# Clustered attention with two mixer blocks: weighted sums of unsplit fp32 probabilities in two column groups, similarities in four, and a new order of steps

### What is the reference?

```python
# q, k, v: (2, 8, 768, 64), fp32; centroids: (8, 16, 64)
q_assign = argmax(einsum('bhsd,hcd->bhsc', q_n, c_n))      # _n: divided by its norm
k_assign = argmax(einsum('bhsd,hcd->bhsc', k_n, c_n))
scores = where(q_assign[..., :, None] == k_assign[..., None, :], scale * q @ k.T, -1e9)
attn = exp(scores - max(scores)); attn = attn / (sum(attn) + 1e-9)
x = attn @ v                                               # (2, 768, 512) after merging heads
x = _moe_ref(x, ...)     # token mixer 768 -> 256 -> 768, channel mixer 512 -> 1536 -> 512
x = _moe2_ref(x, ...)    # theta = x @ w_theta; cos and sin waves; two 768 x 768 token products; channel product
```

### Which lines change?

The transposed probabilities are kept as one fp32 tile `pt` instead of an fp32r high and low part; ScalarE copies the first three key tiles and VectorE the last three. v is loaded as it is and not split. A weighted sum is six fp32 products with 64 stationary columns: even key tiles write partitions 0 to 63 of the PSUM bank, odd ones partitions 64 to 127. ScalarE copies the odd half out, VectorE adds the two into `o_t`, where both heads of the pair lie side by side, so that one set of three transposes serves two heads. The similarities are computed with the centroids stationary (32 columns, four groups of output partitions, 384 moving columns each), copied out by ScalarE and transposed back. The order of the steps of each engine is written out anew, GpSimd no longer splits v or writes x, and VectorE writes x with the division.

```diff
-                v_s = sb(a1, "v_s", [P, 2, NT, 2, D], F32R)
+                v_s = sb(a1, "v_s", [P, 2, NT, D], F32)
                 prob = sb(a1, "prob", [P, 2, S], F32)
-                pt_hi = sb(a1, "pt_hi", [P, 2, NT, HS], F32R)
-                pt_lo = sb(a1, "pt_lo", [P, 2, NT, HS], F32R)
-                onehot = sb(a1, "onehot", [P, NT, 2, 2, 2 * C], BF16)
+                pt = sb(a1, "pt", [P, 2, NT, HS], F32)
+                onehot = sb(a1, "onehot", [P, HT, 2, 2, 2, 2 * C], BF16)
...
+        DEN = [s // HT % 2 * NT + s % HT * 2 + s // NT for s in range(12)]
...
+            def centroids_of(p, first=False):
+                if not first:
+                    pool.wait_ge(s_cen_t, 4)
+                    pool.wait_ge(s_sim_pe, p - 1)
+                pool.tensor_tensor(cen_p[:], cen_t[:].rearrange("p b c -> p (b c)")[:, bass.ds(p * 2 * C, 2 * C)],
+                                   one[:].broadcast_to([P, 2 * C]), ALU.mult).then_inc(s_cen_p, 1)
...
-            def split_v(p, j, first=False):
-                pool.wait_ge(s_raw_v, 16 * p + 16)
-                if not first:
-                    pool.wait_ge(s_pv, 4 * p - 2 + 2 * j)
-                src = raw_v[:, :, j * D:(j + 1) * D]
-                rounded(v_s[:, j, :, 0, :], src, [P, NT, D]).then_inc(s_v_hi, 1)
-                pool.wait_ge(s_v_hi, 2 * p + j + 1)
-                pool.tensor_tensor(v_s[:, j, :, 1, :], src, v_s[:, j, :, 0, :],
-                                   ALU.subtract).then_inc(s_v_split, 1)
-
-            def x_out(p, j, half, n):
-
-                pool.wait_ge(s_x_bank, n + 1)
-                pool.wait_ge(s_rden, 2 * p + j + 1)
-                pool.tensor_tensor(x_tok[:, bass.ds(p * NT + half * HT, HT), j * D:(j + 1) * D], o_sum[:, half, :, :],
-                                   rden[:, j, half * HT:half * HT + HT].unsqueeze(2).broadcast_to([P, HT, D]),
...
-            def sims(p, side, src=raw, bank=7, first=False):
-
-                if side == 0 and not first:
-                    pe.wait_ge(s_oh_rows, p)
-                    pe.wait_ge(s_cen_t, 4)
-                    pe.wait_ge(s_qk_c, p)
-                groups = ps[:, bank, 0:24 * C].rearrange("p (t j s c) -> p t j s c", t=NT, j=2, s=2)
-                centroids = cen_t[:].rearrange("p b c -> p (b c)")[:, bass.ds(p * 2 * C, 2 * C)]
+            def sims_first(side, bank):
+
+                groups = ps[:, bank, 0:24 * C].rearrange("p (t h s j c) -> p t h s j c", t=HT, s=2, h=2, j=2)
                 for t in range(NT):
-                    mm = pe.matmul(groups[:, t, :, side, :], src[:, side, t * P:(t + 1) * P],
-                                   centroids.rearrange("p (j c) -> p j c", j=2), start=True, stop=True)
...
+            def sims(p):
+
+                pe.wait_ge(s_oh_rows, p)
+                pe.wait_ge(s_cen_p, p)
+                pe.wait_ge(s_qk_c, p)
+                for side in range(2):
+                    for half in range(2):
+                        r = (2 * half + side) * 2 * C
+                        mm = pe.matmul(ps[r:r + 2 * C, 7, 0:HS], cen_p[:], raw[:, side, half * HS:(half + 1) * HS],
+                                       start=True, stop=True)
+                mm.then_inc(s_sim_pe, 1)
+
+            def sims_transpose(p):
+
+                pe.wait_ge(s_sim_rows, p)
+                for t in range(HT):
+                    mm = pe.transpose(ps[:, 7, t * P:(t + 1) * P], sim_rows[:, t * P:(t + 1) * P], ident[:])
+                mm.then_inc(s_sims, 1)
...
+            def transposed(p, u, s, first_of_all=False):
+
+                g = 12 * p + s
+                pe.wait_ge(s_exp, g + 1)
+                if not first_of_all:
+                    pe.wait_ge(s_pt[u], g)
                 for i in range(HT):
                     mm = pe.transpose(ps[:, 4 + u, i * P:(i + 1) * P],
-                                      prob[:, slot, (HT * u + i) * P:(HT * u + i + 1) * P], ident[:])
-                mm.then_inc(s_pt, 1)
-
-            def weighted_v(j, half, part):
-
-                for t in range(HT * part, HT * part + HT):
-                    va = v_s[:, j, t, :, :].rearrange("p a d -> p (a d)")
-                    pe.matmul(ps[:, 6, 0:HS], va, pt_lo[:, half, t, :], start=(t == 0), stop=False)
-                    mm = pe.matmul(ps[:, 6, 0:HS], va, pt_hi[:, half, t, :], start=False, stop=(t == NT - 1))
-                if part == 1:
-                    mm.then_inc(s_pv, 1)
-
-            def o_transpose():
+                                      prob[:, s % 2, (HT * u + i) * P:(HT * u + i + 1) * P], ident[:])
+                mm.then_inc(s_pt_pe[u], 1)
...
+            def weighted_v(p, j, half, first_of_all=False):
+
+                n = 4 * p + 2 * j + half
+                pe.wait_ge(s_v[j], 16 * p + 16)
+                pe.wait_ge(s_pt[0], 3 * n + 3)
+                pe.wait_ge(s_pt[1], 3 * n + 3)
+                if j == 0 and half == 0:
+                    if not first_of_all:
+                        pe.wait_ge(s_x, 2 * p)
+                elif j == 1 and half == 1:
+                    pe.wait_ge(s_x, 2 * p + 1)
+                else:
+                    pe.wait_ge(s_ot, n)
+                for t in range(0, NT, 2):
+                    pe.matmul(ps[0:D, 6, 0:HS], v_s[:, j, t, :], pt[:, half, t, :], start=(t == 0), stop=(t == NT - 2))
+                    mm = pe.matmul(ps[D:P, 6, 0:HS], v_s[:, j, t + 1, :], pt[:, half, t + 1, :],
+                                   start=(t == 0), stop=(t == NT - 2))
+                mm.then_inc(s_pv, 1)
...
+            def o_transpose(p, half):
+                pe.wait_ge(s_ot, 4 * p + 2 + half + 1)
                 for i in range(HT):
-                    mm = pe.transpose(ps[:, 6, i * P:(i + 1) * P], o_t[:, i * P:(i + 1) * P], ident[:])
+                    mm = pe.transpose(ps[:, 6, i * P:(i + 1) * P], o_t[:, half, i * P:(i + 1) * P], ident[:])
...
-                for s in range(12):
-                    j, t = s // NT, s % NT
-                    g = 12 * p + s
-                    n = 4 * p + 2 * j
-                    prev = not (first and j == 0)
-                    if t == 2 and prev:
-                        second_half_v(n, j, 1)
-                    if t == 5:
-                        first_half_v(p, n, j, 1, prev)
-                    if not (last and s >= 10):
-                        next_score(p, s + 2)
-                    if s == 3 and not last:
-                        sims(p + 1, 0)
-                    if t == 1 and prev:
-                        second_half_v(n, j, 0)
-                    if t == 4:
-                        first_half_v(p, n, j, 0, prev)
-                    pe.wait_ge(s_exp, g + 1)
-                    for u in range(2):
-                        if not (first and s == 0):
-                            pe.wait_ge(s_pt_lo, 2 * g + u - 1)
-                        transposes(g, s % 2, u)
-                    if s == 3 and not last:
-                        sims(p + 1, 1)
-                    if s == 7 and not last:
-                        pe.wait_ge(s_onehot, p + 3)
-                        oh_transpose()
-                    if (t == 2 and prev) or t == 5:
-                        pe.wait_ge(s_ot, n if t == 2 else n + 1)
-                        o_transpose()
+
+                next_score(p, 2)
+                transposed(p, 0, 0, first_of_all=first)
+                transposed(p, 1, 0, first_of_all=first)
+                if not first:
+                    weighted_v(p - 1, 1, 1)
+                if not last:
+                    sims(p + 1)
+                transposed(p, 1, 1)
+                next_score(p, 3)
+                transposed(p, 0, 1)
+                if not last:
+                    sims_transpose(p + 1)
+                next_score(p, 4)
+                transposed(p, 1, 2)
+                transposed(p, 0, 2)
+                if not first:
+                    o_transpose(p - 1, 1)
+                next_score(p, 5)
+                transposed(p, 0, 3)
+                transposed(p, 1, 3)
+                weighted_v(p, 0, 0, first_of_all=first)
+                next_score(p, 6)
+                transposed(p, 0, 4)
+                transposed(p, 1, 4)
+                next_score(p, 7)
+                transposed(p, 0, 5)
+                transposed(p, 1, 5)
+                next_score(p, 8)
+                transposed(p, 0, 6)
+                transposed(p, 1, 6)
+                next_score(p, 9)
+                transposed(p, 0, 7)
+                transposed(p, 1, 7)
+                weighted_v(p, 0, 1)
+                if not last:
+                    pe.wait_ge(s_onehot, p + 3)
+                    oh_transpose()
+                transposed(p, 1, 8)
+                next_score(p, 10)
+                transposed(p, 0, 8)
+                transposed(p, 1, 9)
+                next_score(p, 11)
+                weighted_v(p, 1, 0)
+                transposed(p, 0, 9)
+                if not last:
+                    next_score(p, 12)
```

(157 more changed lines are left out.)

### What does the profiler show before the change?

One profiled execution on the slowest core, in us unless ns is written; L12 is line 12 of the kernel. 1 busy time (PEld: TensorE's weight loads), 2 busy tenths in 40 slices (PEclk: granted clock), 3 DMA queues, 4 the chain that ended last, 5 costly groups with the idle time before them and its releaser, 6 DMA issues.

```text
span 668.9 us, 11359 instructions
## 1 busy us (share of the span) xinstructions
PE 662.2 (99%) x4071; PEld 638.4 (95%) x4071; DVE 381.4 (57%) x650; ACT 320.8 (48%) x619; POOL 192.0 (29%) x140
## 2 busy tenths in 40 slices
PE   8999999999999999999999999999999999999998
PEld 8899999999999998999999999999999999999997
DVE  5999898989999885552122122322388246561142
ACT  5787878878787885254102102202677135520010
POOL 5875455362525953025000000200244000060000
PEclk8999999999999999999999999999999999999999
DMA  5586545547464511104000000100431000000022
GB/s 218 103 199 186 132 96 127 151 90 184 82 165 94 129 48 48 48 1 141 17 1 1 1 0 0 47 0 1 142 95 52 12 1 2 0 1 1 1 94 95
DMA packets 16976, 46.92 MB, mean 70 GB/s; under 512 B 3024, under 2 KB 5072, under 8 KB 16944
## 3 DMA queue, kind: packets, MB, share of 16 engines
q1 hardware_dynamic: 16944, 46.48, 26.0%
HBM read 24.15 MB, written 3.15 MB: 41 GB/s over the span
## 4 chain that ended last, share of the span: by engine, by line
PE 98%; DVE 1%; ACT 1%; issue 0%; POOL 0%; POOLq 0%
PE ps L460 20%; PE ps L462 20%; PE ps L461 20%; PE ps L500 10%; PE ps L508 5%; PE ps L509 5%; PE ps L492 5%; PE ps L493 5%; PE ps L474 3%; PE ps L515 2%; PE ps L588 1%; PE ps L728 1%; PE ps L646 1%; PE ps L483 1%; DVE neg_max L1097 0%; DVE pt_lo L1133 0%
## 5 line engine op out<-in xcount | busy, mean ns | idle before, releaser
L801 ACT ACTIVATE pt_hi<-ps 128x384 fp32r<-128x384 f32 x192 | 85.0, 489 | 39.3 <-PE ps L500 38.4
L1133 DVE TENSOR_TENSOR pt_lo<-ps,pt_hi 128x384 fp32r<-128x384 f32 x192 | 97.3, 548 | 7.5 <-ACT pt_hi L801 6.2
L1097 DVE TENSOR_REDUCE neg_max<-ps 128x1 f32<-128x768 f32 x96 | 91.0, 949 | 17.5 <-PE ps L493 16.9
L920 ACT ACTIVATE g_s<-ps 128x384 fp32r<-128x384 f32 x48 | 23.6, 492 | 138.9 <-PE ps L462 138.9
L832 ACT ACTIVATE prob<-ps,neg_max 128x768 f32<-128x768 f32 x96 | 86.8, 904 | 5.7 <-DVE neg_max L1097 5.7
L462 PE MATMUL ps<-u_s,ch_s 128*128 128x384 f32 (+1 forms) x256 | 85.5, 334 | 0.0
L460 PE MATMUL ps<-u_s,ch_s 128*128 128x384 f32 (+1 forms) x256 | 85.5, 334 | 0.0
L461 PE MATMUL ps<-u_s,ch_s 128*128 128x384 f32 (+1 forms) x256 | 85.5, 334 | 0.0
L500 PE MATMUL ps<-ident,prob 128*128 128x128 f32 x576 | 82.3, 277 | 0.6 <-DVE pt_lo L1133 0.5
L500 PEld LDWEIGHTS ps<-ident,prob 128*128 128x128 f32 x576 | 66.6, 142 | 10.1 <-issue 2.4
L1197 DVE TENSOR_TENSOR act_u<-ps,act_u 128x384 f32<-128x384 f32 (+1 forms) x32 | 16.9, 555 | 99.5 <-PE ps L462 99.5
(11 more groups left out here) (147 smaller groups left out, 1377.1 us busy)
## 6 DMA issues: line engine op xcount, KB each, us to landing
stage<-ch_dram SPq DMA_DIRECT2D x9, 768.0 KB, 4.4
qa<-pair_s SPq DMA_DIRECT2D x30, 192.0 KB, 3.1
ka<-pair_s SPq DMA_DIRECT2D x30, 192.0 KB, 4.0
raw<-q_dram SPq DMA_DIRECT2D x8, 384.0 KB, 3.2
raw<-k_dram SPq DMA_DIRECT2D x8, 384.0 KB, 4.3
raw_v<-v_dram SPq DMA_DIRECT2D x8, 384.0 KB, 4.1
out_dram<-act_u SPq DMA_DIRECT2D x16, 192.0 KB, 1.9
qb<-pair_s SPq DMA_DIRECT2D x15, 192.0 KB, 3.4
```

Of the source, the lines that this page charges most:

```text
L801: return act.activation(o, i, ACT.Copy)
L1097: dve.tensor_reduce(neg_max[:, s:s + 1], ps[:, 2 * slot2:2 * slot2 + 2, 0:HS], AX.XY, ALU.max, negate=True).then_inc(s_max, 1)
L1133: dve.tensor_tensor(pt_lo[at], ps[:, 4 + u, 0:HS].rearrange("p (k q) -> p k q", k=HT), pt_hi[at], ALU.subtract).then_inc(s_pt_lo, 1)
```

### How long did it take before?

| what | value |
|---|---|
| median of three runs | 670.88 us |
| the profiled execution, its own time and its span | 670.66 us, 668.9 us |
| TensorE (PE) busy | 662.2 us, 99% |
| VectorE (DVE) busy | 381.4 us, 57% |
| ScalarE (ACT) busy | 320.8 us, 48% |
| GpSimd (POOL) busy | 192.0 us, 29% |
| share of PE in the chain that ended last | 98% |
| DVE row maximum (neg_max), one | 949 ns, x96 |
| ACT exponential (prob), one | 904 ns, x96 |
| ACT high part (pt_hi), one | 489 ns, x192 |
| DVE low part (pt_lo), one | 548 ns, x192 |
| granted TensorE clock, mean | 0.997 |

### What was expected?

TensorE's own sequence in the attention stage was taken as the bound. Similarities (7 x 1.4) plus output transposes (8 x 0.65) minus charges (8 x 0.7) gain about 9 us, with some eviction waits also going: 659 us, range 646 to 670.

### Did it help?

Change in run time: -1.6%.

The kernel after takes 660.25 us, median of four runs (659.77 to 660.34), against 670.86 us for the kernel before (670.27 to 672.24) on the same chip: a ratio of 0.9844, 95% interval 0.9833 to 0.9856. That is 10.6 us less. The profiled executions have spans of 668.9 and 658.6 us.

What follows compares the result with a forecast made beforehand.

Steps and rivals of the forecast that it cites:

- TensorE's own sequence sets the time: Attention stage, about 260 of 669 us: TensorE busy 33.97 of 34.00 us; a pair of heads takes about 30 us, eight times.
- Weighted sums gain nothing: Weighted sums on TensorE: 2.14 us per half of a head before; three rounds of unsplit fp32 products at 0.70 us, 2.1 us.
- the way to a slower kernel: Column groups do not overlap: weighted sum 4.2 us, 66 us more, similarities gain nothing, about 732 us; chance of slower 0.25.
- the 0.7 us a pair: Charge per pair of heads: 0.3 us for the score chain's hand-overs, 0.4 us for entering and leaving column groups five times.
- the main sum: Attention stage total: 7 x 1.4 + 8 x 0.65 - 8 x 0.7, a gain of about 9 us.
- Similarities save 1.4 us a pair, output transposes 0.65: TensorE: similarities from 2.5 us to about 0.7 plus 0.33 us, in seven pairs; six fewer output transposes, in eight.
- VectorE and ScalarE get lighter, but were not the limit: Per pair, VectorE's 24 subtractions of 547 ns become 12 copies, ScalarE's 24 evictions become 12; neither engine was the limit.
- waits on evictions: Attention stage: some waits on evictions should also go, on top of the gain of about 9 us; no size given.

### Why was the prediction right, and which of its reasons were not?

**The outcome and its main cause.** The prediction was 659 us with a range of 646 to 670; 660.25 us was measured, 10.6 us less than before. The main cause is the similarities: on TensorE they went from 2.51 to 1.02 us in each of seven pairs. With them alone put back to 24 narrow products, the kernel took 668.97 us, so 8.7 of the 10.6 us hang on them. They do not bring as much by themselves: added alone to the kernel before, they gained 5.5 us. A pair behind the first took 29.92 us before, 29.04 with the similarities alone, 29.53 with everything but them, and 27.97 with the whole change. They save 0.88 us alone, the rest saves 0.39 us alone, and both together save 1.95 us.

**"TensorE's own sequence sets the time": right, and it stayed so.** It was busy 33.97 of 34 us before and 34.00 of 34 us after. The pair got shorter by about 1.96 us: 1.49 us in the similarities and 0.49 us in the output transposes; the scores, the transposes of probabilities, the one-hot transposes and the weighted sums, with the waits among them, came out even (26.36 us before, 26.38 us after).

**"Weighted sums gain nothing": right.** I priced an unsplit product at 0.70 us, as four split streams. It is 0.64 us, two records of 0.32 us; 0.64 is 3.7 times the 0.175 us of a split product. The Trainium skill's page FP8 and Floating Point Precision, TensorE Precision Notes, says that true FP32 takes four passes; the trace's 3.7 times is near it. Six products in two groups take about 2.1 us up to the next work, against 1.07 + 1.14 = 2.21 us before, and about 0.1 us in front of them takes back what is left. Without the overlap of the two column groups the change would have been a loss: with both products in one column group the kernel took 718.86 us. I had named that as the way to a slower kernel and put it at 732 us; the forecast was higher because it had 0.70 for 0.64 us and because the similarities kept their groups in the experiment. (The 732 us also leave out the 0.7 us a pair that the main sum charges.)

**"Similarities save 1.4 us a pair, output transposes 0.65": the first right, the second 0.16 us too high.** Measured by distances of starts: 1.49 and 0.49 us. Three transposes cost 0.24 to 0.26 us and not the 0.33 us that I had taken as half of six.

**"VectorE and ScalarE get lighter, but were not the limit": this step failed.** It is true of the kernel before as it stood and false of the change. With the short similarities alone in the kernel before, TensorE had the same 1.5 us a pair less to do, but a pair became only 0.9 us shorter and the kernel took 664.75 us, a gain of 5.5 us: VectorE was then busy 92%, and transposes waited for its subtractions. And with one VectorE copy of 128x384 more per step in the kernel after, it took 679.08 us, more than the kernel before. In this kernel VectorE, at 91% busy, was not the limit, and it held TensorE up once TensorE's work was cut by 5%. What lets the rest of the gain through is something in the other parts of the change. The likely one is the unsplit probabilities, worth nothing on TensorE: they took away 24 subtractions of 0.55 us and brought 12 copies, and VectorE's busy time in a pair went from 27.1 to 22.6 us. This is argued and not shown. Two rivals were not tested alone. One is the new order of the steps. The other is the time for which a PSUM bank is held: before, ScalarE's high part and VectorE's subtraction stood one behind the other on each bank, and now each bank has one copy; the added VectorE copy lengthened both the load and this time.

**What the sum did not have.** The first pair lost 3.9 us: VectorE's addition of six elements per partition, which now fell in a moment when GpSimd worked on a weight chunk, took 3.29 instead of 0.16 us, TensorE stood for 2.27 us, and a stretch of low granted clock followed on real work instead of on the filler ahead of the first scores (transposes that nothing reads). With GpSimd made to wait for that addition, the kernel took 658.48 us (656.65 to 659.66), and 656.65 us in the execution whose clock stayed full, where the pair took 28.00 instead of 31.90 us. The steady pairs saved more than my sum had (1.96 us each, where the sum gave 1.4 + 0.65 - 0.7 = 1.35 us), since the 0.7 us that I charged for waits and for changing column groups did not show: what those cost was made up for by the cheaper products, twelve rounds a pair at 0.64 instead of 0.70 us. Six pairs at 0.6 us more and one stall of 3.9 us nearly cancel, so the total came out closer than its parts. That is luck. So is part of the last step: the sum gives 9.4 us, or 661.5 us, and the 2.5 us from there to 659 were put down to waits on evictions that no row priced.

### What carries over to other kernels?

Price a change on the bounding engine from distances between starts, and then ask how busy the next engine would be in the shorter period. Here VectorE's 27.1 us would have been 95% of the shorter pair, and only 0.9 of 1.5 us arrived; parts that look neutral on the bounding engine can be what releases the rest. In this kernel small stationary operands over long moving rows in several column groups beat many narrow products over full-width weights: 1.02 us instead of 2.51 us for the same similarities, with the transposes paid. After any reordering look for a tiny VectorE instruction with a duration of microseconds, and at what GpSimd does in that moment.

### What did the runs show of the hardware?

A VectorE addition on SBUF of 128x6 elements was held up by a running GpSimd instruction until that one ended. In the kernel after it was so three times in sixteen, each time with GpSimd at work: the 3.29 us in the first pair, and two shorter ones. VectorE, then GpSimd:

```profile
50.86 1.11 DVE L1169 TENSOR_SCALAR rden<-den 128x6 f32<-128x6 f32 x1
...
210.57 0.43 DVE L1169 TENSOR_SCALAR rden<-den 128x6 f32<-128x6 f32 x1
```

```profile
49.06 2.89 POOL L361 TENSOR_TENSOR pair_s<-raw,one 128x768 fp32r<-128x768 f32 x2 [3.07 <-DMA kb<-pair_s]
...
207.50 3.48 POOL L260 TENSOR_TENSOR ch_s<-stage,ch_s 128x1536 fp32r<-128x1536 f32 x1
```

They end at 51.97 and 211.00, GpSimd's at 51.95 and 210.98. The other thirteen took 0.15 to 0.16 us with GpSimd idle, and so did the sixteen of the kernel before, none of which began well inside a GpSimd instruction. The other kernels bear it out: of this addition there are one held-up case each with the similarities put back (2.28 us) and with the short similarities alone (2.11 us), seven with the added VectorE copy (0.21 to 1.68 us) and six with one column group (0.28 to 0.85 us), and each ends 0.02 to 0.04 us after a GpSimd instruction. The Trainium skill's page SBUF — State Buffer, Who interferes with whom, says that such an addition can take a port pair that it shares with GpSimd, and that the later of the two is blocked until the first ends; the trace agrees. VectorE's reads of PSUM beside the same GpSimd instructions kept their durations (0.94 us for the row maximum at 209.71 us as elsewhere).

An fp32 product with 64 stationary columns and 384 moving ones leaves room for a second one in the other half of the columns, at 0.64 us for both: with both in the same half the kernel took 718.86 us, 58.6 us more. Entering the column groups costs about 0.1 us of TensorE's time: 0.75 us pass from the start of six transposes to the first product (132.43 to 133.18 us), where 0.66 us pass from the start of six transposes to three more (138.50 to 139.16 us). Behind a weighted sum another 0.1 us passes: 0.42 us from the last round to the next work (134.85 to 135.27 us), where a round takes 0.32 us.
